# Three reorderings at the stage changes of a fused attention and feed-forward kernel, and a later weight split in the last stage

**Trace summary.** The page is one execution under the profiler, slowest core; times in us unless marked ns, Lnnn a source line. Parts: engine busy times, 40 slices in busy tenths (PEclk is TensorE's granted clock), DMA queues, the critical chain, the costliest instruction groups (busy, mean ns, idle before and its releaser), DMA issues.

```text
span 482.1 us, 7445 instructions
## 1 busy us (share of the span) xinstructions
PE 463.9 (96%) x2658; PEld 372.5 (77%) x2658; DVE 329.6 (68%) x790; ACT 298.6 (62%) x624; POOL 94.2 (20%) x126
## 2 busy tenths in 40 slices
PE   7899998999999988999999998999999999999997
PEld 4666776788888866888888886888887888888875
DVE  7788885446687566567666665997668776858471
ACT  4899995456774537567675667765265556454541
POOL 4776775013341000000000200043202200000000
PEclk9999999999999998999999999999999999999999
DMA  6666775310001100110101143331000101010011
GB/s 203 225 210 209 243 262 178 139 41 0 1 0 44 44 1 22 46 44 22 46 22 45 44 152 111 109 89 44 0 1 0 46 0 45 0 46 22 24 44 44
DMA packets 17141, 34.50 MB, mean 72 GB/s; under 512 B 3920, under 2 KB 6224, under 8 KB 16976
## 3 DMA queue, kind: packets, MB, share of 16 engines
q1 hardware_dynamic: 17104, 34.03, 21.7%
HBM read 30.87 MB, written 3.15 MB: 71 GB/s over the span
## 4 chain that ended last, share of the span: by engine, by line
PE 87%; DVE 6%; ACT 4%; issue 2%; POOL 1%
PE ps L1580 26%; PE ps L1630 15%; PE ps L1656 14%; PE ps L1604 10%; PE ps L1562 9%; PE ps L1490 3%; PE ps L1445 3%; PE ps L1454 2%; DVE probs L1006 2%; PE ps L1639 2%; PE ps L1500 1%; ACT probs L652 1%; POOL probs L569 1%; PE ps L1663 1%; DVE y_lo_even L1154 0%
## 5 line engine op out<-in xcount | busy, mean ns | idle before, releaser
L1580 PE MATMUL ps<-act_hi,w_out_hi 128*128 128x512 f32 x192 | 74.8, 390 | 1.6 <-DVE w_out_lo L1203 1.6
L1580 PE MATMUL ps<-act_hi,w_out_lo 128*128 128x512 f32 x192 | 74.7, 389 | 0.0
L1580 PE MATMUL ps<-act_lo,w_out_hi 128*128 128x512 f32 x192 | 74.7, 389 | 0.0
L652 ACT ACTIVATE probs<-probs,neg_max 128x272 f32<-128x272 f32 (+2 forms) x96 | 46.7, 490 | 6.3 <-DVE neg_max L1006 6.2
L569 POOL TENSOR_TENSOR probs<-probs,row_inv 128x512 f32<-128x512 f32 (+1 forms) x48 | 45.6, 972 | 21.3 <-DVE row_inv L1019 21.3
L1580 PEld LDWEIGHTS ps<-act_hi,w_out_hi 128*128 128x128 f32 x192 | 36.0, 188 | 9.5 <-DVE w_out_lo L1203 2.1
L1580 PEld LDWEIGHTS ps<-act_lo,w_out_hi 128*128 128x128 f32 x192 | 36.0, 188 | 7.6
L1580 PEld LDWEIGHTS ps<-act_hi,w_out_lo 128*128 128x128 f32 x192 | 36.0, 188 | 7.4
L797 ACT ACTIVATE e_snaps_home<-e_snaps_home 128x512 f32<-128x512 f32 x32 | 20.1, 628 | 34.8 <-DVE e_snaps_home L1225 34.7
L1656 PE MATMUL ps<-w_out_hi,ln_hi 128*128 128x512 f32 x96 | 38.3, 399 | 1.0 <-DVE ln_lo_sb L1349 1.0
L1656 PE MATMUL ps<-w_out_hi,ln_lo_sb 128*128 128x512 f32 x96 | 37.5, 391 | 0.0
(11 more groups left out here) (196 smaller groups left out, 1152.3 us busy)
## 6 DMA issues: line engine op xcount, KB each, us to landing
w_out_ring<-in_w_out SPq DMA_DIRECT2D x32, 256.0 KB, 2.7
w_in_raw<-in_w_in SPq DMA_DIRECT2D x12, 512.0 KB, 3.8
w_out_raw<-in_w_out SPq DMA_DIRECT2D x8, 512.0 KB, 4.7
v_sb<-in_v SPq DMA_DIRECT2D x16, 192.0 KB, 3.4
out<-out_sb SPq DMA_DIRECT2D x12, 256.0 KB, 2.0
k_sb<-in_k_t SPq DMA_DIRECT2D x7, 408.0 KB, 6.7
q_sb<-in_q_t SPq DMA_DIRECT2D x7, 384.0 KB, 5.1
w_out_raw<-in_w_out SPq DMA_DIRECT2D x1, 2048.0 KB, 8.6
```

The costliest lines, as they stand in the source:

```text
L652: last = nc.scalar.activation(probs[:, b, u, cols], probs[:, b, u, cols], ACT.Exp, scale=-1.0, bias=neg_max[:, b, u, i:i + 1], accum_out=r ...
L1580: last = mm(ps[:, Y_BANK[t] + c, :], w[slot][:, c * P:(c + 1) * P], a[slot], start=(first and m == 0), stop=(final and m == 2), skip_group ...
```

**Timings so far.**

| what | value |
|---|---|
| time, median of 3 runs | 483.21 us |
| profiled execution: time, span of its profile | 483.95 us, 482.1 us |
| busy: TensorE (PE) | 463.9 us, 96% |
| busy: VectorE (DVE) | 329.6 us, 68% |
| busy: ScalarE (ACT) | 298.6 us, 62% |
| busy: GpSimd (POOL) | 94.2 us, 20% |
| chain that ended last: PE, DVE, ACT | 87%, 6%, 4% |
| one `project` (12 matmuls), one product (6) in the chain | 2.72 us, 1.36 us |
| last chunk of tile 0, seven-product units, tile 2 alone, second layer begin at | 164.5, 171.5, 297.4, about 340 us |

**Computes.**

```python
x = attention(q, k, v, n_sink, window)             # (2, 8, 768, 64) -> 1536 tokens x 512
h = np.maximum(x @ w_in, 0.0)                      # 512 -> 2048
x = h * h @ w_out                                  # 2048 -> 512, called y below
h = x @ w_in2                                      # 512 -> 1024
e = np.exp(h - h.max(-1)); sm = e / (e.sum(-1) + 1e-09)
solu = h * sm
ln = (solu - mean(solu)) / np.sqrt(var(solu) + 1e-06) * g_ln
out = ln @ w_out2                                  # 1024 -> 512
```

**Patch.** There are four moves, and one new way of sharing buffers. On VectorE the low part of the first unit's weight sums (`w_low(0, 2)`) stands after chunk 14 and no longer after chunk 15. In the first unit ScalarE takes the weight split of the second unit first, and the output copies `y_out(0)` behind the third snapshot copy; VectorE takes its `y_out(0)` behind `split`. TensorE's first projection of tile 2 stands ahead of the last projection of tile 1, and ScalarE and VectorE prepare it (`second(0)`) inside the last unit; the two take their buffers out of order (`out_slot`, `order_of`, `slot_before`), and the third pair of activation buffers has a new place. In the second layer VectorE splits the next pair's y (`y_low`) after `ln_low`, and no longer before the second sum.

```diff
@@ -177,7 +177,7 @@
     ring = Region(54 * KIB, 62 * KIB).take("w1_out_ring", [P, RING, D_MODEL])
     third = Region(32 * KIB, 36 * KIB)
     w1_out_hi3, w1_out_lo3 = third.take("w1_out_hi3", [P, D_MODEL], F32R), third.take("w1_out_lo3", [P, D_MODEL], F32R)
-    third = Region(LATER + 8 * KIB, LATER + 12 * KIB)
+    third = Region(36 * KIB, 40 * KIB)
     act_hi3, act_lo3 = third.take("act_hi3", [P, TILE1], F32R), third.take("act_lo3", [P, TILE1], F32R)
 
 
@@ -244,7 +244,21 @@
 
     def out_slot(n):
 
-        return (n - 2 * FC1 + 2) % 3 if n >= 2 * FC1 else n % 2
+        if n == 2 * FC1 - 1:
+            return 2
+        if n == 2 * FC1:
+            return 1
+        return (n - 2 * FC1 - 1) % 3 if n > 2 * FC1 else n % 2
+
+    def order_of(n):
+
+        return {2 * FC1 - 1: 2 * FC1, 2 * FC1: 2 * FC1 - 1}.get(n, n)
+
+    def slot_before(n):
+
+        if n < 2 * FC1:
+            return n - 2
+        return {0: 2 * FC1 - 3, 1: 2 * FC1 - 2, 2: 2 * FC1, 3: 2 * FC1 - 1}.get(n - 2 * FC1, n - 3)
 
     w1_out_hi_at = [w1_out_hi[:, 0, :], w1_out_hi[:, 1, :], w1_out_hi3[:, :]]
     w1_out_lo_at = [w1_out_lo[:, 0, :], w1_out_lo[:, 1, :], w1_out_lo3[:, :]]
@@ -507,7 +521,7 @@
                 if n < RING:
                     sp.wait_ge(w1_out_ready, 12 + n)
                 else:
-                    sp.wait_ge(w1_out_ready, FC1 + n - RING + 1)
+                    sp.wait_ge(w1_out_ready, order_of(FC1 + n - RING) + 1)
                 sp.dma_start(ring[:, n % RING, :], w1_out[:, n % FC1, :]).then_inc(ring_in[n % RING], 16)
 
             def load_w2_in(s):
@@ -779,8 +793,10 @@
 
             def w_out_high(n):
 
-                if n != 2 * FC1:
-                    wait_projected(act, n - (3 if n > 2 * FC1 else 2))
+                if n == 2 * FC1 - 1:
+                    act.wait_ge(e_prod, NPROD * UNITS)
+                else:
+                    wait_projected(act, slot_before(n))
                 act.wait_ge(ring_in[n % RING], 16 * ((n - FC1) // RING + 1))
                 nc.scalar.activation(w1_out_hi_at[out_slot(n)], ring[:, n % RING, :], ACT.Copy).then_inc(w1_out_hi_done, 1)
 
@@ -827,30 +843,6 @@
                 if j == 14:
                     w_high(0, 2)
 
-            for q in range(UNITS):
-                if q > 0:
-                    e_square(q - 1, 2)
-                    e_square(q - 1, 3)
-                    w_out_high(FC1 + 2 * q - 1)
-                e_copy(q, 0)
-                e_copy(q, 1)
-                if q == 0:
-                    y_out(0)
-                if q + 1 < UNITS:
-                    for part in range(3):
-                        w_high(q + 1, part)
-                else:
-                    for part in range(3):
-                        y_high(0, part)
-                e_square(q, 0)
-                w_out_high(FC1 + 2 * q)
-                e_copy(q, 2)
-                e_square(q, 1)
-                e_copy(q, 3)
-            e_square(UNITS - 1, 2)
-            e_square(UNITS - 1, 3)
-            w_out_high(2 * FC1 - 1)
-
             def w2_in_high(n, b):
 
                 if b == B11:
@@ -869,16 +861,42 @@
             def second(j):
 
                 n = 2 * FC1 + j
-                if j == 0:
-                    act.wait_ge(e_prod, NPROD * UNITS)
-                    act.wait_ge(act_lo_done, 2 * FC1)
-                else:
-                    wait_projected(act, n - 3)
+                wait_projected(act, slot_before(n))
                 act.wait_ge(kept, j + 1)
                 nc.scalar.activation(act_hi_at[out_slot(n)], w1_in_raw[:, j, :, :].rearrange("p c f -> p (c f)"), ACT.Copy).then_inc(second_hi_done, 1)
                 w_out_high(n)
 
-            for j in range(FC1):
+            for q in range(UNITS):
+                last = q == UNITS - 1
+                if q == 0:
+                    for part in range(3):
+                        w_high(1, part)
+                else:
+                    e_square(q - 1, 2)
+                    e_square(q - 1, 3)
+                    w_out_high(FC1 + 2 * q - 1)
+                e_copy(q, 0)
+                e_copy(q, 1)
+                if 0 < q and not last:
+                    for part in range(3):
+                        w_high(q + 1, part)
+                if last:
+                    for part in range(3):
+                        y_high(0, part)
+                e_square(q, 0)
+                w_out_high(FC1 + 2 * q)
+                e_copy(q, 2)
+                if q == 0:
+                    y_out(0)
+                e_square(q, 1)
+                if last:
+                    second(0)
+                e_copy(q, 3)
+            e_square(UNITS - 1, 2)
+            e_square(UNITS - 1, 3)
+            w_out_high(2 * FC1 - 1)
+
+            for j in range(1, FC1):
                 second(j)
                 if j == 8:
                     y_out(1)
@@ -1199,17 +1217,27 @@
 
             def w_out_low(n):
 
-                dve.wait_ge(w1_out_hi_done, n + 1)
+                dve.wait_ge(w1_out_hi_done, order_of(n) + 1)
                 dve.tensor_tensor(w1_out_lo_at[out_slot(n)], ring[:, n % RING, :], w1_out_hi_at[out_slot(n)],
                                   ALU.subtract).then_inc(w1_out_ready, 1)
 
             def split(n):
 
-                u = n % 2
+                square, hi, lo = act_sq[:, n % 2, :], act_hi_at[out_slot(n)], act_lo_at[out_slot(n)]
                 dve.wait_ge(sq_done, n + 1)
-                dve.tensor_copy(act_hi[:, u, :], act_sq[:, u, :]).then_inc(act_hi_done, 1)
+                if n == 2 * FC1 - 1:
+                    dve.wait_ge(e_prod, NPROD * UNITS)
+                dve.tensor_copy(hi, square).then_inc(act_hi_done, 1)
                 dve.wait_ge(act_hi_done, n + 1)
-                dve.tensor_tensor(act_lo[:, u, :], act_sq[:, u, :], act_hi[:, u, :], ALU.subtract).then_inc(act_lo_done, 1)
+                dve.tensor_tensor(lo, square, hi, ALU.subtract).then_inc(act_lo_done, 1)
+                w_out_low(n)
+
+            def second(j):
+
+                n = 2 * FC1 + j
+                dve.wait_ge(second_hi_done, j + 1)
+                dve.tensor_tensor(act_lo_at[out_slot(n)], w1_in_raw[:, j, :, :].rearrange("p c f -> p (c f)"), act_hi_at[out_slot(n)],
+                                  ALU.subtract).then_inc(act_lo_done, 1)
                 w_out_low(n)
 
             def e_sum(q, n):
@@ -1253,10 +1281,8 @@
                 if j == 13:
                     xt_low(3, T4)
                 if j == 14:
-                    w_low(0, 0)
-                    w_low(0, 1)
-                if j == 15:
-                    w_low(0, 2)
+                    for part in range(3):
+                        w_low(0, part)
 
             for q in range(UNITS):
                 if q + 1 < UNITS:
@@ -1269,12 +1295,15 @@
                 else:
                     for part in range(3):
                         y_low(0, part)
+                e_sum(q, 0)
+                split(FC1 + 2 * q)
                 if q == 0:
                     y_out(0)
-                e_sum(q, 0)
-                split(FC1 + 2 * q)
-                for n in range(1, SUMS):
-                    e_sum(q, n)
+                e_sum(q, 1)
+                if q == UNITS - 1:
+                    second(0)
+                e_sum(q, 2)
+                e_sum(q, 3)
             split(2 * FC1 - 1)
 
             def w2_in_sum(b, left, right):
@@ -1287,17 +1316,10 @@
                 dve.wait_ge(w2_in_hi_done, n + 1)
                 dve.tensor_tensor(w2_lo_of[b], w2_raw_of[b], w2_hi_of[b], ALU.subtract).then_inc(w2_in_ready, 1)
 
-            def second(j):
-
-                n = 2 * FC1 + j
-                dve.wait_ge(second_hi_done, j + 1)
-                dve.tensor_tensor(act_lo_at[out_slot(n)], w1_in_raw[:, j, :, :].rearrange("p c f -> p (c f)"), act_hi_at[out_slot(n)],
-                                  ALU.subtract).then_inc(act_lo_done, 1)
-                w_out_low(n)
-
             b11, b12, b21, b22 = (w2_in_raw[:, n, :, :] for n in range(4))
             for j in range(FC1):
-                second(j)
+                if j > 0:
+                    second(j)
                 if j == 0:
                     dve.wait_ge(w2_in_sem[0], 16)
                     dve.wait_ge(w2_in_sem[1], 16)
@@ -1392,13 +1414,13 @@
                     norm(2 * k - 2)
                     norm(2 * k - 1)
                 sum_up(k, 0)
-                if k > 0 and not last:
-                    for part in range(3):
-                        y_low(k + 1, part)
                 sum_up(k, 1)
                 lowest(2 * k)
                 if k > 0:
                     ln_low(2 * k - 2)
+                if k > 0 and not last:
+                    for part in range(3):
+                        y_low(k + 1, part)
                 sum_up(k, 2)
                 weigh(2 * k)
                 count(2 * k)
@@ -1567,7 +1589,7 @@
             def project(t, j, slot, first, final):
 
                 n = FC1 * t + j
```

(9 more changed lines are left out.)

**Outcome.** The edit saved 1.7% of the run time.

The changed kernel took 475.65 us (median of 4 runs, 475.55 to 476.31), the kernel before 484.0 us on the same chip (482.51 to 485.22, 4 runs). The ratio is 0.9826 with a 95% interval of 0.9806 to 0.9845: 8.35 us less.

The account below looks back on a forecast made before the run. TensorE, busy 96% of the span, was taken to bound the kernel. Gains 1.5 + 1.9 + 1.5 - 0.5 + 1.6 + 1.0 = 7.0 us, plus 0.6, gave 483.2 - 7.6 = 475.6 us, range 473.8 to 479.0.

Parts of the forecast that it names:

- The weight sums' low part: First unit: product 0's wait for the low part goes, since the 1.22 us operation fits VectorE's hole before chunk 15; gain 1.5 us.
- The first unit's order: First unit: with y copies behind it the third snapshot comes earlier; product 5 waits 0.5 us, not 2.4; gain 1.9 us.
- The clock: After product 5's 2.4 us wait: granted clock 0.59 for 3.7 us stays at full speed without the long wait; gain 1.5 us.
- A give-back of 0.5 us in the second unit: Second unit: ScalarE runs about 2 us later and brings one short wait; loss 0.5 us.
- Tile 2's first projection: End of tile 1: the 2.72 us projection covers the wait for the last chunk's low part; gain 1.6 us.
- The y splits: Second layer: the wait for ln_lo, which stood behind 2.2 us of y splits, goes; gain 1.0 us.
- The slower first matmuls: After each wait: first matmuls, slower by about 0.3 us, no longer lose it; gain 0.6 us more.
- The feared way to the other side: Several units: ScalarE, behind, makes TensorE wait, each wait bringing a low clock; 485 us. Slower by over 0.5%: chance 0.02.

**Why the prediction was right.**

The forecast was 475.6 us with a range of 473.8 to 479.0, and the kernel took 475.65 us. Its starting point was 483.2 us and its gain 7.6 us; measured side by side the kernel before took 484.0 us and the gain was 8.35 us. So the single value is better than the sum behind it, and that is luck: a start 0.8 us too low and a gain 0.75 us too small cancelled.

The main cause of the gain is that TensorE, which is busy 96% of the span and bounds the kernel, waited at four places for work of ScalarE and VectorE (2.4, 1.6, 1.5 and 1.0 us), of which only 0.4 us of the first is left, and that it no longer works at the low clock after that one. Cutting the traces of both kernels at the same work places 8.15 us of gain behind the last chunk of tile 0: 5.43 us from there to the second seven-product unit, 1.80 us from there to the second layer, and 0.92 us inside the second layer. Before the last chunk the traced execution of the changed kernel was 0.5 us longer, in code that the change does not touch. Each term of the sum was then measured by putting one part of the change back and comparing the stretch in which it lies.

- **The weight sums' low part, forecast 1.5 us.** Right in kind, and 1.83 us in size. With this part alone put back the kernel took 478.56 us, the wait of 1.5 us was there again, and the stretch was 1.83 us longer. VectorE idled 2.75 us before the last chunk, and the 1.22 us operation fitted there.
- **The first unit's order, forecast 1.9 us.** Right. The wait for the third snapshot went from 2.4 to 0.4 us (forecast 0.5). With the order put back the kernel took 478.03 us and the stretch was 2.03 us longer. The moves of both engines count: with only ScalarE's order put back it was 0.86 us longer, and VectorE's 1.28 us of copies, which stood further along in the same chain, make the rest of 1.17 us.
- **The clock, forecast 1.5 us.** The amount was right, 5.43 - 1.83 - 2.03 = 1.57 us, but the cause was told too simply. The forecast read it as the consequence of the 2.4 us wait. With that wait alone put back, the traced execution kept a granted clock of 1.00; with the 1.5 us wait some 12 us ahead of it as well, the traced one ran at 0.51 for 3.4 us. Nor is it in every execution, by the times: of 19 executions of the kernel before whose clocks are on record, 6 had a mean clock of 0.999 or more and took 482.6 to 482.96 us, 13 had 0.996 or less and took 483.83 to 486.16 us. Where the clock fell was traced in one of them only. The Trainium skill, "TensorE: Matmul & The Clock Gate", section "What's actually happening", names two states of the clock, 1.2 and 2.4 GHz. This case agrees: matmuls start 0.227 us apart at full clock and 0.43 us apart in the low stretch.
- **A give-back of 0.5 us in the second unit.** The term that was furthest off. ScalarE, later by 2 us from the first unit on, was to bring one short wait; the view of waits has none there. Four products of that unit take 5.58 us and not the 5.44 us that they take with the first unit's old order, and the stretch from there to the second layer is 0.15 us longer (140.22 against 140.07 us), so about 0.15 us came back.
- **Tile 2's first projection, forecast 1.6 us.** Right in kind, and 1.94 us in size. With the old order put back the kernel took 478.25 us, the wait of 1.6 us came back, and the stretch was 1.94 us longer.
- **The y splits, forecast 1.0 us.** Right in size, 0.93 us, but from two halves. With the splits put back ahead of the second sum the kernel took 477.01 us, and the wait of 1.0 us cost 1.3 us with what comes behind it. But in the changed kernel the 2.07 us of splits stand ahead of the third sum, and about 0.3 us were lost some 8 us later. When work is moved on a busy engine, what it then stands ahead of has to be priced too.
- **The slower first matmuls, forecast 0.6 us in all.** Too small. Each wait that went took about 0.3 us more with it than its length: 1.83 for 1.5, 1.94 for 1.6, 1.3 for 1.0, about 0.9 us for the three. The snapshot wait, which shrank and did not go, kept its 0.3 us.

Together 1.83 + 2.03 + 1.57 - 0.15 + 1.94 + 0.93 = 8.15 us. The feared way to the other side, that ScalarE stays behind and TensorE waits in several units, did not come: from the third unit to the last the chain of the changed kernel has every product at the settled 1.36 us.

**What to carry to other kernels.**

At a stage change, follow the engines' fixed orders backwards from the operation that the bounding engine waits for, and ask of each operation in that chain whether the wait needs it or whether it only stands ahead. Such a move can need two engines at once: with ScalarE's old order back 0.86 us of 2.03 were lost, since each engine had its own copies in the chain; VectorE's old order alone was not tried. The gain of each move is best priced by cutting both traces at the same work: stretches that a move does not touch agree within 0.05 us, where the part before them differs by up to 1.9 us from one execution to another.

The Trainium skill, "Perfetto Trace Analysis", section "Optimization Strategy", says to find the gaps on the engine that matters and then which instruction's semaphore ends them. This case agrees: the four longest gaps behind the attention part, 6.5 us, shrank to 0.4 us, and with the 1.57 us of low clock this makes 7.7 of the 8.15 us.

**What the runs showed of the hardware.**

In both traced executions of kernels in which TensorE waited 1.5 us and, some 12 us later, 2.4 us, the granted clock fell within 1.2 us after the second wait and stayed low for 3.4 us: the kernel before and the one with both parts of the first unit put back. With the 1.5 us wait alone and with the 2.4 us wait alone the one traced execution of each kept 1.00. Each was traced once, and each kernel also had untraced executions with a mean clock of 0.995 or less that took about 0.8 us or more longer than its others. So it is not shown that both waits are needed.

A wait costs more than the length that the view gives, about 0.3 us: 0.16 us because it is counted from the end of a record of 0.39 us where matmuls start 0.227 us apart, and most of the rest because the second matmul behind it starts 0.34 us after the first. The 2.4, 1.6, 1.5 and 1.0 us waits show it, and so does the 0.4 us wait of the changed kernel, behind which 24 matmuls take 5.74 us and not 5.44.

The mean clock of an execution does not say what a low clock cost. With ScalarE's order alone put back, the two executions with a mean clock of 0.996 took 476.38 and 476.48 us, and the two with 1.000 took 477.38 and 477.51 us. In the profiled one of them the low stretch lay in the attention part:

```profile
8.00:12.00 4.00, 3.98 (x20) 2.14 (x20) 3.15 (x17) 4.00 (x17) 1.57 (x2) 0.57 0.69 223
```

TensorE was paired there with a ScalarE that was busy for the whole 4.00 us. That execution reached the last `hidden` of tile 0 at 164.22 us, and one with a clock of 0.57 in the same place, of the kernel with the last projection put back, at 164.88 us; five traced executions without a low stretch in the attention part reached it at 164.51 to 165.01 us. So a low clock there seems to cost nothing, though it was not tried by itself. Some 18 us later it did cost: with both parts of the first unit put back a low stretch between 26 and 30 us made the same attention work take 8.42 us and not 7.43.
